# The first product of the last two token blocks by one level of Strassen, and attention units at a shorter step

### Which function is being tuned?

```python
# q, k, v: (4, 8, 576, 64); w_in: (512, 2048); w_out: (2048, 512); all float32
out_d  = softmax(q_d @ k_d.T / 8) @ v_d        # q_d, k_d, v_d: means of 4 positions
out_up = repeat(out_d, 4)
local  = softmax(where(|i - j| < 4, q @ k.T / 8, -1e9)) @ v
x = (out_up + local) as (2304 tokens, 512)
h = x @ w_in                                   # "first product"
g = h * tanh(softplus(h))                      # mish
out = g @ w_out                                # "second product"
```

### What was edited?

- Blocks 0 to 3 keep the plain first product. For blocks 4 and 5 together, w_in (features by K) and x (K by two blocks) are taken as 2 by 2 matrices of halves: for each of 8 pairs of feature tiles (q), seven half products of 6 matmuls each (`product`) stand for eight. GpSimd makes the sums of w_in's parts (`sum_sides`, four operations on 128x256, and `low_sides`, on 128x512 and 128x1280), ScalarE rounds them (`round_sides`), and the sums live in three slots, one over the old place of w_in and two over the attention's buffers. VectorE and ScalarE make the seven operands of x once.
- The results of a pair gather in banks 0 to 2: ScalarE copies three partial sums out (`copy_sum`), VectorE adds them back, and Mish is applied to four tiles. Two of those are block 4's and feed the second product at once; the two of block 5 are kept in SBUF (`later`), and block 5's 16 second products come at the end, one after another.
- Attention units 9 to 23 come at a step of 5.8 half slots instead of 8 and end within block 3; exponentials, normalization, turns and outputs of a unit move with it. The x of units 12 and 16 to 23 is kept in float32 until its place is free.

```diff
-TO_EXPS = 3
-TO_TURNS = 6
+PLAIN = BLOCKS - 2
+QUADS = FT // 2
+SLOTS = 3
+SIDE = KT // 2 * P
...
-    return 2 * FT * (n // HP - 1) + 8 * (n % HP) - SOONER
-
-
-SCORES_AT = {half_slot(n): n for n in range(2 * HP + 1, UNITS)}
-OUTPUTS_AT = {half_slot(n + 1): n for n in range(2 * HP, UNITS)}
-EXPS_AT = {(half_slot(n) + TO_EXPS) // 2: n for n in range(2 * HP, UNITS)}
-TURNS_AT = {half_slot(n) + TO_TURNS: n for n in range(2 * HP, UNITS)}
+    return 2 * FT - SOONER if n <= 2 * HP else 2 * FT + 5 + 29 * (n - 2 * HP - 1) // 5
+
+
+STEADY = range(2 * HP, UNITS)
+SCORES_AT = {half_slot(n): n for n in STEADY[1:]}
+OUTPUTS_AT = {half_slot(n + 1): n for n in STEADY}
+EXPS_AT = {max(half_slot(n) + 1, 2 * FT): n for n in STEADY}
+INVERSES_AT = {max(half_slot(n) + 2, 2 * FT): n for n in STEADY}
+TURNS_AT = {half_slot(n + 1) - (2 if n == 2 * HP else 1): n for n in STEADY}
+
+EARLY = 3 * HP
+KEPT = (EARLY,) + tuple(range(PLAIN * HP, UNITS))
+EARLY_AT = 2 * FT * 2
+
+A11, A12, A21, A22, S1, S2, S3, S4 = range(8)
+B11, B21, T1, T2, T3, T4, B22 = range(7)
+PRODUCTS = ((A11, B11, 0), (A12, B21, 1), (S2, T2, 0), (S3, T3, 2), (S1, T1, 0), (S4, B22, 0), (A22, T4, 2))
+FIRSTS = (0, 1, 3)
+
+
+def plain_done(f):
+
+    return FT * (PLAIN - 1) + f + 1
+
+
+def operand_free(t):
+
+    return plain_done((4 * 4 * SIDE * 2 + (t + 1) * 4 * 2 * TB - 1) // (4 * KT * P))
+
+
+def w_out_tile(j, f):
+
+    return f if j < PLAIN else f // 2 + QUADS * (f % 2)
...
+                def load_sides(q):
+                    if q == 0:
+                        sp.wait_ge(hidden_ready, plain_done(3))
+                    elif q < SLOTS:
+                        sp.wait_ge(x_rounded, UNITS)
+                    else:
+                        sp.wait_ge(product_ready, 7 * (q - SLOTS + 1))
+                    for half in range(2):
+                        sp.dma_start(sides_raw[q % SLOTS][:, 2 * half:2 * half + 2].rearrange("p s c -> p (s c)"),
+                                     w_in_l[q + QUADS * half]).then_inc(sides_loaded[q % SLOTS], 16)
...
+                load_sides(1)
+                load_sides(2)
+                store(PLAIN - 1)
+                for q in range(SLOTS, QUADS):
+                    load_sides(q)
...
+                def sum_sides(q):
+                    x = sides_raw[q % SLOTS]
+                    pool.wait_ge(sides_loaded[q % SLOTS], 32 * (q // SLOTS + 1))
+                    nc.gpsimd.tensor_tensor(x[:, S1], x[:, A21], x[:, A22], ALU.add).then_inc(sides_summed, 1)
+                    nc.gpsimd.tensor_tensor(x[:, S3], x[:, A11], x[:, A21], ALU.subtract).then_inc(sides_summed, 1)
+                    pool.wait_ge(sides_summed, 4 * q + 2)
+                    nc.gpsimd.tensor_tensor(x[:, S2], x[:, S1], x[:, A11], ALU.subtract).then_inc(sides_summed, 1)
+                    pool.wait_ge(sides_summed, 4 * q + 3)
+                    nc.gpsimd.tensor_tensor(x[:, S4], x[:, A12], x[:, S2], ALU.subtract).then_inc(sides_summed, 1)
+
+                def low_sides(q):
+                    i = q % SLOTS
+                    pool.wait_ge(sides_summed, 4 * q + 4)
+                    for n, part in enumerate((slice(A11, A21), slice(A22, S4 + 1))):
+                        pool.wait_ge(sides_rounded, 2 * q + n + 1)
+                        nc.gpsimd.tensor_tensor(sides_low[i][:, part], sides_raw[i][:, part],
+                                                sides_high[i][:, part].bitcast(F32), ALU.subtract).then_inc(sides_split, 1)
+
...
+                low_sides(0)
+                for q in range(1, QUADS):
+                    sum_sides(q)
+                    low_sides(q)
...
+                def product(q, i):
+                    a, b, bank = PRODUCTS[i]
+                    place = banks[:, bank, 0:TB]
+                    if i == 0:
+                        pe.wait_ge(sides_split, 2 * q + 1)
+                        if q == 0:
+                            out_taken(pe, UNITS)
+                            pe.wait_ge(t_split, 1)
+                        else:
+                            pe.wait_ge(mish_ready, FT * PLAIN + 4 * q - 1)
+                    elif i == 1:
+                        if q == 0:
+                            pe.wait_ge(t_split, 2)
+                        else:
+                            pe.wait_ge(g_split, FT * PLAIN + 2 * q - 1)
+                    elif i == 2:
+                        pe.wait_ge(sides_split, 2 * q + 2)
+                        pe.wait_ge(sum_copied, 3 * q + 1)
+                        if q == 0:
+                            pe.wait_ge(t_split, 5)
+                    elif i == 3:
+                        if q > 0:
+                            pe.wait_ge(c_ready, 3 * q)
+                    elif i == 4:
+                        pe.wait_ge(sum_copied, 3 * q + 2)
+                    elif i == 5:
+                        pe.wait_ge(sum_copied, 3 * q + 3)
+                        if q == 0:
+                            pe.wait_ge(t_split, 6)
+                    else:
+                        pe.wait_ge(c_ready, 3 * q + 2)
+                    for k in range(2):
+                        cols = slice(P * k, P * (k + 1))
+                        high, low = sides_high[q % SLOTS][:, a, cols], sides_low[q % SLOTS][:, a, cols]
+                        for n, (w, x) in enumerate(((high, xt_high), (high, xt_low), (low, xt_high))):
+                            last = nc.tensor.matmul(place, w, x[:, b, k], start=(i in FIRSTS and k == 0 and n == 0),
+                                                    stop=(k == 1 and n == 2),
+                                                    skip_group_check=i not in FIRSTS)
+                    last.then_inc(product_ready, 1)
...
+                    if j < PLAIN - 1:
+                        for f in range(FT - LAG, FT - 1):
+                            second_product(j, f)
+                second_product(PLAIN - 1, FT - 3)
+                product(0, 0)
+                product(0, 1)
+                second_product(PLAIN - 1, FT - 2)
+                product(0, 2)
+                product(0, 3)
+                product(0, 4)
+                second_product(PLAIN - 1, FT - 1)
+                product(0, 5)
+                product(0, 6)
+                for q in range(1, QUADS):
+                    for i in range(5):
+                        product(q, i)
+                    second_product(PLAIN, 2 * q - 2)
+                    product(q, 5)
+                    product(q, 6)
+                    second_product(PLAIN, 2 * q - 1)
+                second_product(PLAIN, FT - 2)
+                second_product(PLAIN, FT - 1)
+                for f in range(FT):
+                    second_product(BLOCKS - 1, f)
...
+                def make_rest(k):
+                    n = PLAIN * HP
+                    dve.wait_ge(x_rounded, n + 7 + k)
+                    dve.wait_ge(hidden_ready, operand_free(T4))
+                    nc.vector.tensor_tensor(xt_raw[:, T3, k], kept(n + 6 + k), kept(n + 4 + k),
+                                            ALU.subtract).then_inc(t_made, 1)
+                    dve.wait_ge(t_made, 3 * k + 2)
+                    nc.vector.tensor_tensor(xt_raw[:, T2, k], xt_raw[:, T3, k], kept(n + k), ALU.add).then_inc(t_made, 1)
+                    dve.wait_ge(t_made, 3 * k + 3)
+                    nc.vector.tensor_tensor(xt_raw[:, T4, k], kept(n + 2 + k), xt_raw[:, T2, k],
+                                            ALU.subtract).then_inc(t_made, 1)
+
+                def low_rest(k):
+                    dve.wait_ge(t_made, 3 * k + 4)
+                    dve.wait_ge(t_rounded, 4 + k)
+                    nc.vector.tensor_tensor(xt_low[:, T2:T4 + 1, k], xt_raw[:, T2:T4 + 1, k],
+                                            xt_high[:, T2:T4 + 1, k].bitcast(F32), ALU.subtract).then_inc(t_split, 1)
+
+                def add_c11(q):
+                    dve.wait_ge(product_ready, 7 * q + 2)
+                    dve.wait_ge(sum_copied, 3 * q + 1)
+                    x = banks[:, 1, 0:TB]
+                    nc.vector.tensor_tensor(x, x, first_sum[:], ALU.add).then_inc(c_ready, 1)
+
+                def add_c22(q):
+                    dve.wait_ge(product_ready, 7 * q + 4)
+                    dve.wait_ge(sum_copied, 3 * q + 3)
+                    nc.vector.tensor_tensor(later(q, 1), banks[:, 2, 0:TB], third_sum[:], ALU.add).then_inc(c_ready, 1)
+
+                def add_c21(q):
+                    dve.wait_ge(product_ready, 7 * q + 7)
+                    dve.wait_ge(sum_copied, 3 * q + 2)
+                    nc.vector.tensor_tensor(c21[:], banks[:, 2, 0:TB], second_sum[:], ALU.add).then_inc(c_ready, 1)
+
...
+                make_rest(1)
+                low_rest(1)
+                low_operand(6, B22, x_late[:, 2:4, 0:TB])
+                for q in range(QUADS):
+                    if q > 0:
+                        add_c21(q - 1)
+                    add_c11(q)
+                    if q > 0:
```

(176 more changed lines are left out.)

137 lines of the change are left out of this document (93 added, 44 removed).

### What did one profiled run look like?

One profiled execution on the slowest core, in us unless ns is written; L12 is line 12 of the kernel. 1 busy time (PEld: TensorE's weight loads), 2 busy tenths in 40 slices (PEclk: granted clock), 3 DMA queues, 4 the chain that ended last, 5 costly groups with the idle time before them and its releaser, 6 DMA issues.

```text
span 491.7 us, 10850 instructions
## 1 busy us (share of the span) xinstructions
PE 478.7 (97%) x4380; PEld 429.9 (87%) x4380; DVE 237.5 (48%) x495; ACT 201.6 (41%) x434; POOL 112.5 (23%) x188
## 2 busy tenths in 40 slices
PE   8688999999999999999999999999999999999997
PEld 7578898989989988999889889898998898999995
DVE  4847888454653644544635345435355253222220
ACT  3668476654633424525514444244355151211111
POOL 4788714323203303023022022022020110000000
PEclk9979999999999999999999999999999999999999
DMA  7994075133330230530300301101112000100001
GB/s 260 296 367 138 1 257 170 49 88 95 112 110 18 91 109 1 173 105 6 109 24 33 122 1 55 58 1 57 67 55 57 23 0 2 65 0 1 0 1 64
DMA packets 23729, 39.89 MB, mean 81 GB/s; under 512 B 2688, under 2 KB 12160, under 8 KB 23680
## 3 DMA queue, kind: packets, MB, share of 16 engines
q1 hardware_dynamic: 23680, 39.21, 25.1%
HBM read 34.48 MB, written 4.72 MB: 80 GB/s over the span
## 4 chain that ended last, share of the span: by engine, by line
PE 91%; DMA 3%; SPq 2%; DVE 1%; issue 1%; ACT 1%; POOL 1%; DVEq 0%; POOLq 0%
PE banks L731 40%; PE banks L716 39%; PE banks L666 2%; PE banks L647 2%; PE banks L586 2%; DMA v_win<-in_v_win 2%; PE banks L685 2%; PE banks L619 1%; PE banks L629 1%; PE banks L601 1%; SPq L334 1%; DMA w_out_raw<-in_w_out 1%; ACT w_in_high L1130 1%; POOL prob_pool L482 0%; POOL prob L474 0%
## 5 line engine op out<-in xcount | busy, mean ns | idle before, releaser
L716 PE MATMUL banks<-x_high,w_in_high 128*128 128x384 f32 x384 | 130.7, 340 | 1.8 <-DVE g_low L948 1.5
L946 DVE CAST g_high<-banks 128x384 fp32r<-128x384 f32 x96 | 53.3, 555 | 162.7 <-PE banks L731 121.3
L716 PE MATMUL banks<-x_high,w_in_low 128*128 128x384 f32 x384 | 129.4, 337 | 0.0
L716 PE MATMUL banks<-x_low,w_in_high 128*128 128x384 f32 x384 | 128.8, 335 | 0.0
L1139 ACT ACTIVATE banks<-banks 128x384 f32<-128x384 f32 x96 | 45.4, 476 | 194.2 <-PE banks L716 194.0
L731 PE MATMUL banks<-w_out_high,g_high 128*128 128x512 f32 x288 | 115.1, 400 | 0.0
L731 PE MATMUL banks<-w_out_high,g_low 128*128 128x512 f32 x288 | 113.4, 394 | 0.0
L731 PE MATMUL banks<-w_out_low,g_high 128*128 128x512 f32 x288 | 113.1, 393 | 0.0
L474 POOL TENSOR_TENSOR prob<-prob,small 128x432 f32<-128x432 f32 x24 | 22.7, 944 | 253.7 <-DVE small L907 253.7
L716 PEld LDWEIGHTS banks<-x_high,w_in_high 128*128 128x128 f32 x384 | 72.1, 188 | 5.9 <-DVE g_low L948 2.2
L716 PEld LDWEIGHTS banks<-x_low,w_in_high 128*128 128x128 f32 x384 | 72.1, 188 | 2.8
(11 more groups left out here) (72 smaller groups left out, 489.3 us busy)
## 6 DMA issues: line engine op xcount, KB each, us to landing
v_win<-in_v_win SPq DMA_DIRECT2D x24, 256.0 KB, 3.3
v_in<-in_v SPq DMA_DIRECT2D x32, 168.0 KB, 4.3
k_t<-in_k SPq DMA_DIRECT2D x16, 290.0 KB, 3.7
q_t<-in_q SPq DMA_DIRECT2D x24, 192.0 KB, 3.9
out<-stage SPq DMA_DIRECT2D x17, 256.0 KB, 2.1
k_win<-in_k_win SPq DMA_DIRECT2D x20, 216.0 KB, 4.0
w_out_raw<-in_w_out SPq DMA_DIRECT2D x16, 256.0 KB, 5.0
w_in_raw<-in_w_in SPq DMA_DIRECT2D x16, 256.0 KB, 10.0
```

The lines of the kernel that those rows point to most:

```text
L716: last = nc.tensor.matmul(hidden[:, g % HB, 0:TB], w, x[:, k, cols], start=(k == 0 and i == 0), stop=(k == KT - 1 and i == 2))
L946: nc.vector.tensor_copy(g_high[:, g % GB], x).then_inc(g_rounded, 1)
```

### How fast was the old version?

| | |
|---|---|
| median of the timed runs | 492.3 us |
| the profiled execution: its span | 491.7 us |
| TensorE busy | 478.7 us (97%) |
| VectorE, ScalarE, GpSimd busy | 237.5, 201.6, 112.5 us |
| DMA queues' share of 16 engines | 25.1% |
| chain of waits: TensorE's share | 91% |
| chain: line 731 (second product), line 716 (first product) | 40%, 39% |

### What was predicted before the run?

TensorE was taken to bound the kernel where the change acts: 492.3 - 8.4 (matmuls saved) + 5.7 (new waits) = 489.6 us, taken as 489.0 because some waits may be hidden better; range 485.3 to 493.5.

### Faster or slower?

| | before | with the change |
|---|---|---|
| median of the timed runs | 491.97 us (491.0 to 493.58) | 533.46 us (530.26 to 536.13) |
| profiled execution: span | 491.7 us | 528.3 us |
| TensorE busy / idle | 478.7 / 13.0 us | 482.1 / 46.2 us |
| mean granted clock of TensorE | 0.993 | 0.977 |

What follows compares the result with a forecast made beforehand.

Steps and rivals of the forecast that it cites:

- the closer attention: Attention units, one half slot between turns and outputs and some steps of 5: costs 0 to 3 us, taken as 0.7.
- The rival that was named: ScalarE and VectorE, in fixed order, delay 15 denser units 0.5 us each: 7.5 us, about 496 us; chance of slower 0.15.
- The seam between the first two pairs of Strassen tiles: Between pairs 0 and 1: product(1, 0) needs a Mish behind ScalarE's copies out and rounding; TensorE stands about 3 us.
- The store and copy of block 4 ahead of block 5's second products: No first product between blocks 4's and 5's second products: third accumulator waits for store (2.1 us) and copy, about 1 us.
- The start of the first pair: Start of pair 0: ScalarE rounds x operands and pair 1's sides ahead of the first partial sum, about 1 us.
- GpSimd does not bind the pairs: Strassen pairs: GpSimd's sums and low parts take about 7 us, under the pair's 7.4 + 4.2 us on TensorE.
- The saving of 8.4 us: Last two blocks' first products: 384 matmuls fall to 336; 48 left out at 0.175 us each save 8.4 us.

### Why was the prediction wrong?

It forecast 489.0 us: 8.4 us of matmuls saved, about 5.7 us of new waits. Measured were 533.46 us, outside its range of 485.3 to 493.5.

- **Main cause, and the step that failed: "the closer attention costs another 0 to 3 us; I take 0.7".** It cost 20.3 us of waits, and clock on top. The new loop of VectorE runs `split_g`, the split of an MLP tile into its high and low parts, ahead of the combine (`up` added to a unit's outputs) and the maxima when the unit falls on an odd half slot, and once more ahead of its inverses. The first split waits for a second product that runs behind the burst, the second for a Mish that ScalarE now runs behind the exponentials and a table load. From the copy of `up` to the normalization a unit took 8.5 us before and takes over 12 at five units (10.6 at a sixth). TensorE's transposes wait for it: 18.8 us at these six units, 20.3 us in all. With the first of these splits moved behind the unit's combine and maxima and the second behind its inverses, and nothing else, the waits are 1.5 us and the kernel takes 504.05 us, 29 us less. That is most of the loss of 41 us.
- **Putting the old order back on VectorE is not enough.** The kernel before also had a split ahead of the maxima and one ahead of the inverses; only the combine stood first. With that order in the changed kernel 12.1 us of the waits stay, and it takes 519.14 us. The shorter step took the slack away: TensorE comes to the transposes 10.6 us behind the copy of `up`, where it was 12.5 us before, and the normalization then comes after 11.2 us. The second split's wait for the Mish behind the exponentials, 3.1 us, is the part that the kernel before did not have.
- **The rival that was named: half right.** It said that ScalarE and VectorE, in fixed order, hold up each of the 15 denser units by 0.5 us, 7.5 in all. Fixed order was the mechanism, but it was priced evenly: six units cost 18.8 us and the nine on even half slots together 1.2. The pace alone loses next to nothing: at 5.8 half slots with the split later the waits are 1.5 us, and at 6 half slots that are all even they are 0.7 us with the order untouched. The Trainium skill says (DVE: scalar operands, raw-bit mode, write accounting and state across instructions, section "Flops that outlive an instruction") that VectorE's queue is one in-order queue; the traces agree, with a combine whose inputs stood ready at about 216 us and that ran at 219.6.
- **A term left out: the clock.** The sum had only waits. In the profiled execution TensorE was granted its lower level, 1.2 GHz in place of 2.4, in or shortly behind six of its seven waits of 2.8 us and more; at the seventh, also of 2.8 us, the clock stayed full. The mean clock fell from 0.993 to 0.977, so at most 528.3 x 0.023 = 12.1 us of work are lost where it was 491.7 x 0.007 = 3.4, 8.7 us more; it is less as far as the low clock fell into the waits themselves. The Trainium skill (TensorE: Matmul & The Clock Gate, section "What's actually happening") states that the array's default is the gated clock and that activity releases it; the stretch from 228 to 238 us, which begins in a wait of 3.3 us, has a granted clock of 0.66, which agrees.
- **A wait not seen: the store behind the loads.** SyncE's new order puts a block's stores behind loads that wait for the burst of the same half slot. ScalarE stood 6.3 us before its third copy and TensorE 4.6 us for `g_low`. With the stores issued first the time fell from 504.05 to 499.56 us.
- **The seam between the first two pairs of Strassen tiles: right.** About 3 us were forecast, by copies out, rounding and a Mish on ScalarE; the trace has 3.0 us at that product. The store in it took less than forecast: ScalarE waited 1.7 us for it, not 2.5. With the copies moved, the wait mostly moved along (0.8 and 1.3 us).
- **The store and copy of block 4 ahead of block 5's second products:** about 1 us forecast, 2.6 us in the changed kernel and 0.7 to 1.2 in the four variants with the later split. ScalarE waited 3.4 us for the store here and 1.9 us with the copies moved; why the store took longer stays open.
- **The start of the first pair:** about 1 us forecast, 0.8 us measured; the product starts just as ScalarE's copy of the first partial sum ends (392.4 us), behind its roundings. **GpSimd does not bind the pairs:** right, their matmuls run without a gap.
- **The saving of 8.4 us: right as work.** Forty-eight matmuls put back on top of the three repairs (split later, stores first, copies later) are 8.4 us of full-speed work on TensorE and 5.9 us of time (496.01 to 501.94).

The sum of the profiled executions: 36.6 us more are 33.2 of idle time (46.2 less 13.0), of which TensorE's waits by name make about 32, and 3.4 of busy time: up to 8.7 of clock, less 8.4 saved, and at least 3.1 us that the records don't assign. Even with the three repairs the kernel takes 496.01 us against 493.08 of the kernel before beside it: between 95 us and the end TensorE waits about 9.5 us, where it waited for nothing before, so the saving is still spent.

### What carries over to other kernels?

Where several engines run fixed orders, a schedule change is to be walked through on each of them, not only on the one that binds: for every blocking wait that has moved, ask what stands behind it in the same queue, and for each parity or phase at which it can fall. An order that was harmless can fail at a shorter step, since it lived on slack. A helper that was last in a slot (here the split of g) must stay behind the chain that others wait for; the same holds for stores and loads in one DMA-issuing queue. And waits of some microseconds on TensorE are to be priced with the clock that can come with them.

### What did the runs show of the hardware?

The same 4332 matmul records took 482.1 us of busy time in the changed kernel and 473.1 us with the split moved. By the mean clocks (0.977 and 0.989 of spans of 528.3 and 501.5 us) about 6.6 of these 9.0 us are the clock (528.3 x 0.023 less 501.5 x 0.011). With it, 17.8 us of idle time taken away were worth 24.4 us of span, 1.4 times their own length. The lower level does not follow from a wait's length alone: of the waits of 2.8 us in the changed kernel one (289.24) came with a fall to 0.55 from 290 to 292 us and one (270.85) with none, 1.00 from 270 to 278 us. The ten timed runs of the variant with the three repairs had mean clocks of 0.993 to 1.000, so a difference of that size, up to 3.5 us, between two kernels need not come from their waits.
